# Mixing over tokens: blocks turned in transposing mode, and the low-rank sums taken with U stationary

### What does this kernel compute?

```python
x = np.ascontiguousarray(attn_out.transpose(0, 2, 1, 3)).reshape(B, S, H * D)   # 2 x 768 x 512
xt = x.transpose(0, 2, 1)
h = xt @ U @ V                          # U 768 x 32, V 32 x 768
u = x + h.transpose(0, 2, 1)
ch = np.maximum(u @ w_ch1, 0.0) @ w_ch2
return (u + ch).astype(np.float32)
...
```

### What was edited?

- `mix_cross` turns each piece in transposing mode against the identity alone; U's columns leave it.
- x^T U is made per batch by `sum_low(b)` on TensorE: U's high and low parts (64 columns) are stationary, and 512 columns of `x`'s high part, then of its low part, move through for each of six groups of tokens, 12 matmuls a batch. ScalarE copies the half from U's low part out of PSUM (`rest_low`), VectorE adds the other half (`add_low`), ScalarE makes two copies of the high part (`high_low`), VectorE the low part (`low_low`). `turn_low` and `take_low` go.
- ScalarE rounds `x` one head behind attention (`high_x`, in the seventh step of each head's period), and GpSimd makes its low part (`split_x`) in `act_hi` and `act_lo`, whose place is free until the mixing.
- The order of the mixing's steps on TensorE, ScalarE and VectorE is written out anew.

```diff
--- before.py
+++ after.py
...
         def mix_slot(i):
...
-            return psum[:, at:at + 2 * BANK].rearrange("p (a n) -> p a n", a=2)[:, :, 0:3 * (P + R)].rearrange(
+            return psum[:, at:at + 2 * BANK].rearrange("p (a n) -> p a n", a=2)[:, :, 0:3 * P].rearrange(
...
+            def split_x(g, par, b):
+
+                h = 2 * g + par
+                cols = bass.ds((h - b * H) * D, D)
+                pool.wait_ge(x_split_hi, h + 1)
+                pool.sem_inc(passed_pool, 1)
+                pool.tensor_tensor(x_lo[b][:, :, cols], x[:, b, :, cols], x_hi[b][:, :, cols].bitcast(F32),
+                                   ALU.subtract).then_inc(x_split, 1)
...
             def pair_of_heads(g, b, last=False, behind_x=None):
...
                 low_qk(g, 1)
+                if behind_x is not None:
+                    split_x(g - 2, 1, behind_x)
...
                 split_v(g, 1)
+                split_x(g - 1, 0, b)
                 normalize(g - 1, 1, b, 2)
...
             sum_first()
             for m in range(NT // 2):
                 normalize(NH // 2 - 1, 0, B - 1, m)
+                if m == 0:
+                    split_x(NH // 2 - 2, 1, B - 1)
+            split_x(NH // 2 - 1, 0, B - 1)
             for i in range(len(FIRST_BLOCKS)):
                 first_high_A(i)
...
             for m in range(NT // 2):
                 normalize(NH // 2 - 1, 1, B - 1, m)
+            split_x(NH // 2 - 1, 1, B - 1)
             low_B(1)
...
+            def high_x(h, b):
+
+                cols = bass.ds((h - b * H) * D, D)
+                act.wait_ge(pair_done, NT // 2 * (h + 1))
+                nc.scalar.copy(x_hi[b][:, :, cols], x[:, b, :, cols]).then_inc(x_split_hi, 1)
...
                     if j in (4, 6):
                         take_weighted(h, par, (j - 4) // 2)
+                    if j == 7 and b is not None:
+                        high_x(h - 1, b)
...
                         nc.scalar.copy(V_parts[:], V_raw[:]).then_inc(V_high, 1)
+                        nc.scalar.copy(U_parts[:, :, 0:R], U_raw[:]).then_inc(U_high, 1)
...
+                    if last and j == 8:
+                        rest_low(0)
+                        high_low(0)
...
+            def rest_low(b):
+
+                act.wait_ge(low_summed, b + 1)
+                if b:
+                    act.wait_ge(low_added, b)
+                nc.scalar.copy(low_rest, psum[R:2 * R, 7 * BANK:7 * BANK + DM]).then_inc(low_rest_out, 1)
+
+            def high_low(b):
+
+                act.wait_ge(low_added, b + 1)
+                for part in (0, 2):
+                    nc.scalar.copy(low_T[b][part * R:(part + 1) * R, :], low_sum).then_inc(low_high, 1)
...
+            take_block(0)
+            take_block(1)
+            high_x(NH - 1, 1)
+            high_act(0)
+            take_block(2)
+            high_act(1)
+            take_block(3)
+            high_act(2)
+            rest_low(1)
+            high_act(3)
+            high_B(1)
+            high_low(1)
+            tile(0, 0)
+            take_block(4)
...
+            def add_low(b):
+
+                dve.wait_ge(low_rest_out, b + 1)
...
+                nc.vector.tensor_tensor(low_sum, psum[0:R, 7 * BANK:7 * BANK + DM], low_rest, ALU.add
+                                        ).then_inc(low_added, 1)
+
+            def low_low(b):
...
+                nc.vector.tensor_tensor(low_T[b][R:2 * R, :], low_sum, low_T[b][0:R, :].bitcast(F32), ALU.subtract
                                         ).then_inc(low_split, 1)
...
                     if j in (6, 8):
                         add_parts(h, par, (j - 4) // 2)
-                    if last and j == 5:
-                        sum_low(0)
...
-                    if last and j == 7:
-                        sum_low(1)
...
+                    if last and j == 8:
+                        add_low(0)
+                        low_low(0)
...
                 for t in range(NT):
+                    last = nc.tensor.matmul(mix_slot(i)[:, t // 3, t % 3, :], x[:, b, t, j * P:(j + 1) * P], identity[:],
+                                            start=(t % 3 == 0), stop=True, is_transpose=True, skip_group_check=True)
+                last.then_inc(mix_crossed, 1)
+
+            def sum_low(b):
+
+                pe.wait_ge(x_split, H * (b + 1))
+                pe.wait_ge(U_split, 1)
+                pe.wait_ge(*((low_added, b) if b else (parts_added, NTILE // 2 - 1)))
+                for t in range(NT):
+                    for i, part in enumerate((x_hi, x_lo)):
+                        last = nc.tensor.matmul(psum[0:2 * R, 7 * BANK:7 * BANK + DM], U_parts[:, t, :], part[b][:, t, :],
+                                                start=(t == 0 and i == 0), stop=(t == NT - 1 and i == 1))
+                last.then_inc(low_summed, 1)
...
             def mix_back(i):
...
-                pe.wait_ge(low_taken, i + 1)
+                pe.wait_ge(low_split, b + 1)
...
                         weigh(h, par, 2, 1)
                         if last:
-                            turn_low(0)
+                            sum_low(0)
                     if j == 8:
...
                         if last:
                             mix_cross(2)
-                            turn_low(1)
                         turn_back(h, par, 2)
...
-            for i in range(NX - 1):
-                mix_back(i)
...
+            mix_back(0)
+            mix_back(1)
+            mix_cross(3)
+            mix_back(2)
+            mix_cross(4)
+            mix_back(3)
+            sum_low(1)
+            mix_cross(5)
+            mix_cross(6)
+            up(0, 0, 0)
+            mix_back(4)
+            mix_back(5)
+            mix_back(6)
+            mix_cross(7)
             up(1, 1, 0, between=lambda: mix_back(NX - 1))
```

More of the change, by code:

```diff
@@ L129, in build @@
         UP_AT = NX - 2
-        U_turn = sb("U_turn", [P, NT, P + R])
+        U_raw = sb("U_raw", [P, NT, R])
+        U_parts = sb("U_parts", [P, NT, 2 * R], F32R)
         V_raw = sb("V_raw", [R3, S])
         V_parts = sb("V_parts", [R3, S], F32R)
-        low_sum = sb("low_sum", [P, R])
-        low_parts = sb("low_parts", [P, 3, R])
-        low_T = [sb(f"low_T{i}", [R3, P], F32R) for i in range(2)]
+        low_T = [m[0:R3, 0:DM] for m in qk_hi]
         act_hi = sb("act_hi", [P, B, KT, S], F32R)
         act_lo = sb("act_lo", [P, B, KT, S], F32R)
+        x_hi, x_lo = ([m[:, b, :, :].rearrange("p c n -> p (c n)").rearrange("p (t n) -> p t n", t=NT) for b in range(B)]
+                      for m in (act_hi, act_lo))
         x_flat = x[:].rearrange("p b t n -> p (b t n)")
@@ L198, in build @@
         gated = qk_scaled
+        low_rest, low_sum = qk_scaled[0:R, 0:DM], conv_all[0:R, 0:DM]
         kept = [gate[:, 0:HALF], gate[:, HALF:S], conv_all[:, 0:HALF]]
@@ L254, in build @@
         pair_done = sem("pair_done")
-        U_laid = sem("U_laid")
+        U_high = sem("U_high")
+        U_split = sem("U_split")
+        x_split_hi = sem("x_split_hi")
+        x_split = sem("x_split")
         V_high = sem("V_high")
@@ L259, in build @@
         low_summed = sem("low_summed")
+        low_rest_out = sem("low_rest_out")
+        low_added = sem("low_added")
         low_high = sem("low_high")
         low_split = sem("low_split")
-        low_turned = sem("low_turned")
-        low_taken = sem("low_taken")
         mix_up = sem("mix_up")
@@ L317, in mix_slot @@
             at = (i % 3) * 2 * BANK
-            return psum[:, at:at + 2 * BANK].rearrange("p (a n) -> p a n", a=2)[:, :, 0:3 * (P + R)].rearrange(
+            return psum[:, at:at + 2 * BANK].rearrange("p (a n) -> p a n", a=2)[:, :, 0:3 * P].rearrange(
                 "p a (t n) -> p a t n", t=3)
-        def low_at(i):
-            return 7 * BANK + i % 2 * P if i <= UP_AT else (i - 2) % 3 * 2 * BANK
         def first_rows(i):
@@ L475, in _ @@
                 load_v(2 + par, par)
-            sp.dma_start(U_turn[:, :, P:P + R], U.rearrange("(t p) r -> p t r", p=P)).then_inc(mix_loaded, 16)
+            sp.dma_start(U_raw[:], U.rearrange("(t p) r -> p t r", p=P)).then_inc(mix_loaded, 16)
             for i in range(3):
@@ L624, in split_v, with pair_of_heads @@
                                    ALU.subtract).then_inc(v_split, 1)
-            def pair_of_heads(g, b, last=False):
+            def pair_of_heads(g, b, last=False, behind_x=None):
                 choose(2 * g)
@@ L657, in _ @@
             scale_qk(1, 1)
[L658 to L661, removed]
+            pair_of_heads(1, 0)
+            with pool.Fori(2, H // 2 + 1) as g:
+                pair_of_heads(g, 0, behind_x=0)
+            pair_of_heads(H // 2 + 1, 1, behind_x=0)
+            with pool.Fori(H // 2 + 2, NH // 2 - 1) as g:
+                pair_of_heads(g, 1, behind_x=1)
+            pair_of_heads(NH // 2 - 1, B - 1, last=True, behind_x=1)
             def low_A(q, k):
@@ L808, in take_weighted, with period @@
```

(156 more changed lines are left out.)

### What does the profiler show before the change?

The page is one execution under the profiler, slowest core; times in us unless marked ns, Lnnn a source line. Parts: engine busy times, 40 slices in busy tenths (PEclk is TensorE's granted clock), DMA queues, the critical chain, the costliest instruction groups (busy, mean ns, idle before and its releaser), DMA issues.

```text
span 656.6 us, 12957 instructions
## 1 busy us (share of the span) xinstructions
PE 650.6 (99%) x4221; PEld 610.9 (93%) x4221; DVE 466.8 (71%) x820; ACT 418.7 (64%) x885; POOL 285.8 (44%) x339
## 2 busy tenths in 40 slices
PE   8999999999999999999999999999999999999997
PEld 8899999999999999999999999999999999999996
DVE  6899999999999996964444666444443478867655
ACT  7788888888888887754444454355443347556554
POOL 3556666555566433265555555777754100000000
PEclk9899999999999999999999999999999999999999
DMA  5665545455653331012222222212221212222422
GB/s 131 163 178 134 135 126 125 122 139 151 143 148 102 91 103 49 17 49 66 74 76 78 77 64 66 65 65 65 64 65 49 81 38 63 64 64 64 130 65 96
DMA packets 36382, 59.85 MB, mean 91 GB/s; under 512 B 7984, under 2 KB 14608, under 8 KB 36336
## 3 DMA queue, kind: packets, MB, share of 16 engines
q1 hardware_dynamic: 36112, 59.03, 32.9%
q10 hardware_dynamic: 224, 0.23, 0.1%
HBM read 36.72 MB, written 4.62 MB: 63 GB/s over the span
## 4 chain that ended last, share of the span: by engine, by line
PE 97%; DVE 2%; issue 0%; ACT 0%; DVEq 0%
PE psum L1753 20%; PE psum L1723 17%; PE psum L1685 11%; PE psum L1645 10%; PE psum L1611 10%; PE psum L1779 10%; PE psum L1623 10%; PE psum L1586 3%; PE psum L1803 2%; PE psum L1656 2%; PE psum L1566 1%; PE psum L1827 0%; DVE neg_max L1192 0%; PE psum L1598 0%; DVE probs_T_lo L1203 0%
## 5 line engine op out<-in xcount | busy, mean ns | idle before, releaser
L1203 DVE TENSOR_TENSOR probs_T_lo<-psum,probs_T_hi 128x384 fp32r<-128x384 f32 x192 | 97.6, 550 | 4.1 <-ACT probs_T_hi L798 4.0
L1192 DVE TENSOR_REDUCE neg_max<-psum 128x1 f32<-128x768 f32 x96 | 91.4, 953 | 9.6 <-PE psum L1611 6.4
L788 ACT ACTIVATE probs<-psum,neg_max 128x768 f32<-128x768 f32 x96 | 87.6, 913 | 4.3 <-DVE neg_max L1192 3.6
L1623 PE MATMUL psum<-identity,probs 128*128 128x128 f32 x576 | 79.9, 275 | 0.9 <-DVE probs_T_lo L1203 0.9
L1645 PE MATMUL psum<-probs_T_hi,v_parts 128*128 128x256 f32 x288 | 79.3, 305 | 0.0
L710 POOL TENSOR_TENSOR k_B<-rawB,q_B 128x512 fp32r<-128x512 f32 x32 | 41.6, 1301 | 71.0 <-ACT q_B L868 71.0
L1645 PE MATMUL psum<-probs_T_lo,v_parts 128*128 128x256 f32 x288 | 72.3, 280 | 0.0
L1611 PE MATMUL psum<-k_A,q_A 128*128 128x512 f32 x192 | 70.5, 370 | 0.5 <-ACT probs L788 0.5
L1623 PEld LDWEIGHTS psum<-identity,probs 128*128 128x128 f32 x576 | 65.9, 141 | 2.1 <-issue 1.6
L1611 PE MATMUL psum<-k_B,q_B 80*128 80x512 f32 x192 | 61.2, 342 | 0.0
L798 ACT CAST probs_T_hi<-psum 128x384 fp32r<-128x384 f32 x96 | 46.1, 480 | 23.0 <-PE psum L1623 21.9
(11 more groups left out here) (240 smaller groups left out, 1868.9 us busy)
## 6 DMA issues: line engine op xcount, KB each, us to landing
rawB<-in_moe_w_ch SPq DMA_DIRECT2D x32, 256.0 KB, 2.6
k_A<-qk_hi SPq DMA_DIRECT2D x30, 192.0 KB, 4.2
rawA<-in_moe_w_ch SPq DMA_DIRECT2D x16, 256.0 KB, 3.3
qk_raw<-in_moe_w_ch SPq DMA_DIRECT2D x16, 256.0 KB, 3.0
rawA<-in_moe_w_in SPq DMA_DIRECT2D x16, 256.0 KB, 2.7
rawB<-in_moe_w_out SPq DMA_DIRECT2D x16, 256.0 KB, 3.0
qk_raw<-in_q SPq DMA_DIRECT2D x16, 192.0 KB, 3.3
v_raw<-in_v SPq DMA_DIRECT2D x16, 192.0 KB, 2.4
```

The lines of the kernel that those rows point to most:

```text
L788: nc.scalar.activation(probs[s][:], psum[:, s * 2 * BANK:s * 2 * BANK + S], ACT.Exp, bias=neg_max[:, i % 4:i % 4 + 1], scale=1.0, accum_ou ...
L1192: nc.vector.tensor_reduce(neg_max[:, i % 4:i % 4 + 1], psum[:, s:s + S], AX.X, ALU.max, negate=True).then_inc(maxed, 1)
L1203: nc.vector.tensor_tensor(lo[:, t0:t1, cols], bank(b, (t1 - t0) * P).rearrange("p (t n) -> p t n", n=P), hi[:, t0:t1, cols].bitcast(F32), ...
L1623: last = nc.tensor.transpose(psum[:, at:at + P], probs[i % 2][:, t * P:(t + 1) * P], identity[:])
```

### What were the times without the change?

| | before |
|---|---|
| time, median of 3 runs | 657.21 us (656.79 to 658.32) |
| the profiled execution's own time | 658.42 us |
| its span | 656.6 us |
| TensorE matmul busy | 650.6 us (99%) |
| VectorE busy | 466.8 us (71%) |
| ScalarE busy | 418.7 us (64%) |
| GpSimd busy | 285.8 us (44%) |
| chain that ended last | TensorE 97%, VectorE 2% |

### Did it help?

Slower: a run takes 1.6% more time than it did.

The changed kernel takes 668.38 us (median, 667.00 to 668.88) against 657.09 us for the kernel before beside it: ratio 1.0156, 95% interval 1.0138 to 1.0173. It is slower by about 10.3 us, and the profiled spans differ by as much (666.8 against 656.6 us).

What follows compares the result with a forecast made beforehand. The prediction took TensorE to bound the kernel, with the order of steps in the mixing setting the end. Its terms, 9 - 2 + 1.4, plus 0 to 1 for attention, gave about 8 us longer: 665.0 us, range 659.5 to 669.

Steps and rivals of the forecast that it cites:

- The hold on GpSimd: Mixing, GpSimd: block work held behind rounding of head 14 until about 253.7; first normalization up to 9.5 us later.
- The token sum's passes: Mixing, behind the normalization: VectorE's sum of weighted parts, then add, two copies and subtract make 3 us.
- The start of the first product with V: Mixing, TensorE: the first product with V starts near 264 instead of 255.25, about 9 us later.
- 2 us that were to come back: First product with V to first up product: ScalarE's copies make about 9 us instead of 11.1, so 2 come back.
- What moves behind the first up product: End of the mixing, TensorE: a cross product and two V products move behind the first up product, 1.4 us.
- Attention: During attention ScalarE gets 0.5 us a head, mostly into idle time: 0 to 1 us in all.
- TensorE's own sum: Mixing: cross products fall from 15.0 to about 7 us, 24 matmuls add at most 8; some microseconds less at most.
- The other way that was named: Mixing: rounding and split come early, GpSimd's blocks not held, shorter cross products show, about 654 us; chance of faster 0.10.

### Why was the prediction right?

The forecast was 665 us, from 659.5 to 669, slower with a chance of 0.86; measured were 668.4 us, 1.56% above the kernel before. The main cause is the one forecast: TensorE waits 7.4 us for the token sum (x^T U, split into its parts) ahead of the first product with V, where it had hardly waited at all, because GpSimd is held for 8.17 us and the token sum's passes through ScalarE and VectorE stand behind that.

- **The hold on GpSimd.** Forecast: GpSimd waits for ScalarE's rounding of head 14, which stands behind the Sigmoid, so that its block work (the low parts of the first weights) begins near 253.7 instead of 244.18 and the first normalization of head 15 near 261. Measured: 253.21 and 259.99, with GpSimd idle for 8.17 us. The normalization moved by 7.9 us and the block work by 9.0, mostly because a wait of 0.72 us on ScalarE inside the block work fell away. With GpSimd's split of head 14 (the low part of `x`) moved behind the block work the kernel took 664.06 us (ratio 1.0093), the normalization was back at 252.02 and the first product with V 4.2 us sooner. The same hold put alone into the kernel before made it 664.72 us (ratio 1.0096).
- **The token sum's passes.** Forecast: sum of parts, add, two copies and low part in a row, 3 us. Measured: 260.49 to 263.57, 3.1 us. The forecast counted them behind the hold; the runs show that they cost on their own too. With the split moved, TensorE still waited 3.3 us for them, and with them left out for batch 0 besides, the kernel took 658.95 us (ratio 1.0018). So of the 1.56 points, taken away in this order, the hold is 0.63, which is waiting time alone, for the clock stayed at 0.50 for 5.5 us without it; the passes are 0.75, the wait of 3.3 us and the half clock; and 0.18 are left. The shares in the other order were not measured, and the hold alone in the kernel before cost 0.96, with a half clock of its own.
- **The start of the first product with V.** Forecast: near 264, about 9 us later. Measured: 263.72, 8.5 us later. That it came so close is partly luck: the normalization came 1.0 us sooner than forecast, and 0.7 us that the forecast did not count, most of it the normalization's own time, came in behind it.
- **The term that was mis-sized: 2 us that were to come back.** Forecast: from the first product with V to the first up product about 9 us instead of 11.1. Measured: 11.2 (263.72 to 274.91), nothing came back. The granted clock was 0.50, the lower of its levels of 1.2 and 2.4 GHz, for 5.6 us behind the wait. With matmuls on zeros put into the wait, and nothing else changed, the stretch took 9.1 us (263.83 to 272.91) at a clock of 1.00, which is the size forecast; the kernel took 666.90 us, within the noise of the changed kernel's time. With the split moved as well the stretch took 9.1 instead of 11.0. The Trainium skill says, on the page "TensorE: Matmul & The Clock Gate", Part 1, that the default state is throttled and activity releases the throttle. The trace agrees: 0.50 behind a wait in which TensorE did nothing, 1.00 again from 270.0, and 1.00 behind the same wait filled.
- **What moves behind the first up product.** Forecast: 1.4 us for a cross product and two products with V. Measured from the first up product to the second: 6.4 us (274.91 to 281.28) instead of 4.65 (266.38 to 271.03), 1.7 more.
- **Attention.** Forecast: 0 to 1 us. Measured: none; TensorE's waits from 15 to 245 us are 1.0 us after and 1.1 before, and it reaches the first cross products 0.15 us sooner.
- **TensorE's own sum.** Forecast: cross products down to about 7 us, 24 matmuls for at most 8, in all some microseconds less at most. Measured: cross products 15.0 us before and 7.8 after, part of these at half clock; the matmuls for the token sums 2.8 us for the first twelve (252.48 to 255.26) and 3.0 for the second (269.30 to 272.31, begun at half clock). TensorE's busy time is 650.9 us against 650.6, with matmuls at half clock in it; in the run without hold and passes, which ran the mixing at 1.00, it is 645.7, and up to 1.4 of these 4.9 us come from before the mixing. So the saving is there in busy time, and none of it in the kernel's time.

By places: 8.5 to the first product with V, 0.1 from there to the first up product, 1.7 to the second, 10.2 us in all, and the spans differ by 10.2. The other way that was named, that GpSimd isn't held and the time falls to about 654, was not what the runs without the hold gave: 664.06 us with the passes, 658.95 without them. With neither hold nor passes in the way, ScalarE was busy for 7.92 of the 9.10 us up to the first up product. Counted from TensorE's last turn ahead of the first cross products, that product came 0.7 us sooner than in the kernel before and the stretch behind it took 1.7 us more, so nothing of TensorE's saving reached the end. Whether another order of the mixing would turn the saved work into time was not tried.

### What carries over to other kernels?

Extra work for an engine with idle time is free only where it is put: an instruction that waits for another engine also holds everything behind it in its own engine's list, so follow that list to whoever waits for its last entry. A sum moved onto TensorE needs the passes that bring its result back, one after another through other engines, and they need something for TensorE to do meanwhile. Count a wait of TensorE with the slower matmuls behind it.

### What did the runs show of the hardware?

- With the split moved alone TensorE was idle from 256.1 to 259.5, and its granted clock was 0.50 for the 5.5 us that follow, the same as behind an idle stretch from 256.3 to 263.7. With hold and passes out TensorE had no such stretch, and the clock stayed at 1.00.
- Matmuls on zeros kept the clock at 1.00: 120 of 128 columns in bf16 took 6.86 us, and the four products with V behind them took 0.94 us instead of 1.62.
- Turning a 128 x 128 block of f32 took one instruction in transposing mode, and two in a plain product with the identity and U's 32 columns beside it: 48 against 96 instructions for the same 48 blocks. At a clock of 1.00 six blocks took 0.82 us in transposing mode and 1.79 so. What a plain product with the identity alone takes was not run.
